# Filling the score tiles' decay rows by broadcast DMA instead of by GpSimd additions

### What is the reference?

```python
scores = scale * np.matmul(q, k.transpose(0, 1, 3, 2))
log_f = np.log(np.clip(f, 0.0001, 1.0))
cum = np.cumsum(log_f, axis=-1)
decay = cum[:, :, :, None] - cum[:, :, None, :]
scores = np.where(causal, -1000000000.0, scores + decay)   # causal: key after query
scores = scores - np.max(scores, axis=-1, keepdims=True)
attn = np.exp(scores)
attn = attn / (np.sum(attn, axis=-1, keepdims=True) + 1e-09)
x = np.matmul(attn, v)                     # heads side by side: 2304 x 512
h = x @ w_in;  x = (np.maximum(h, 0.0) + alpha * np.minimum(h, 0.0)) @ w_out
h = x @ w_in2; y = (0 if h <= -1, h if h >= 1, else (h + 1) ** 2 / 4) @ w_out2
```

### What does the change do?

The cumulated row is no longer kept once. VectorE makes five copies, one per query tile, each less the cumulated value at the tile's first row, and they go to DRAM. The term of the query row itself is left out, since it is the same for all keys of a row and drops out in the softmax. For each score tile a DMA broadcasts its row over the tile's partitions right into the probability buffer, after the transposes of two passes before; GpSimd adds only the mask to the diagonal block. The column table, its transposes and its transfer go, the load of the rows moves from -2.05 to -1.58 in the three-tile passes, and the places of the tiles in the buffer move a little.

```diff
--- before.py
+++ after.py
@@ -49,7 +49,7 @@
 
 QK_FIRST, QK_COLS = [0, QW[0]], QW[0] + KW[0]
 Q_AT, K_AT = [0, KW[1]], [QW[0], 0]
-OFF = [0, P, 3 * P, 0, KEYS[3]]
+OFF = [0, 2 * P, 4 * P, 0, KEYS[3]]
 PCOLS = KEYS[3] + QT * P
 SCALE = D ** -0.5
 MASKED = -1e9 / SCALE
@@ -126,11 +126,11 @@
 WHEN = {
     "load_qk": ([-3.35], [-2.75]),
     "load_v": ([-0.45], [-0.25]),
-    "load_ncum": ([-2.05], [-1.6]),
+    "load_ncum": ([-1.58], [-1.6]),
     "high": ([-2.65], [-2.05]),
     "k_low": ([-1.85], [-1.8]),
     "q_low": ([-2.3], [-1.85]),
-    "decay": ([-1.45, -1.35, -1.25], [-1.0, -0.95]),
+    "mask": ([-1.3], [-1.0]),
     "score": ([-1.55, -1.5, -0.85], [-1.1, -0.7]),
     "reduce": ([-1.25, -0.6, -0.6], [-0.75, -0.35]),
     "exp": ([-1.1, -0.45, -0.35], [-0.4, -0.2]),
@@ -162,7 +162,7 @@
 def pass_steps(j, time, slot, kinds=None):
 
     p = pass_of(j)
-    return [(time + at * slot, (kind, j, PASS_TILES[p][i] if kind in ("decay", "score", "reduce", "exp") else i))
+    return [(time + at * slot, (kind, j, PASS_TILES[p][i] if kind in ("score", "reduce", "exp") else i))
             for kind, times in WHEN.items() for i, at in enumerate(times[p]) if kinds is None or kind in kinds]
 
 
@@ -241,8 +241,7 @@
 
     x_dram = nc.dram_tensor("x_scratch", (B, P, KC, S), F32, kind="Internal").ap()
     y_dram = nc.dram_tensor("y_scratch", (NBLK, P, KC, BLK), F32, kind="Internal").ap()
-    ncum_dram = nc.dram_tensor("ncum_scratch", (NH, S), F32, kind="Internal").ap()
-    ccol_dram = nc.dram_tensor("ccol_scratch", (P, NH, QT), F32, kind="Internal").ap()
+    ncum_dram = nc.dram_tensor("ncum_scratch", (NH, QT, S), F32, kind="Internal").ap()
 
     with ExitStack() as ctx:
         def sb(name, shape, dt=F32, scope=ctx):
@@ -281,8 +280,6 @@
         k_lo = sb("k_lo", [P, 2, S], F32R)
         v_raw = sb("v_raw", [P, 2, QT, D])
         v_st = sb("v_st", [P, 2, QT, 2 * D], F32R)
-        ncum_row = sb("ncum_row", [P, 2, S])
-        cum_col = sb("cum_col", [P, 2, QT])
         prob = sb("prob", [P, 2, PCOLS])
         mark = sb("mark", [P, 2, QT])
         nmax = sb("nmax", [P, 2, QT])
@@ -292,8 +289,7 @@
             f_sb = sb("f_sb", [NH, S], scope=early)
             logf = sb("logf", [NH, S], scope=early)
             zero_row = sb("zero_row", [NH, S], scope=early)
-            ncum = sb("ncum", [NH, QT * P], scope=early)
-            ccol = sb("ccol", [P, NH, QT], scope=early)
+            ncum = sb("ncum", [NH, QT, S], scope=early)
         pt_hi = sb("pt_hi", [P, 2, max(map(max, GCOLS))], F32R)
         pt_lo = sb("pt_lo", [P, 2, max(map(max, GCOLS))], F32R)
         x_head = sb("x_head", [D, 2, max(QW)])
@@ -308,12 +304,11 @@
         s_clip, s_log, s_zero = sem("f_clipped"), sem("log_done"), sem("zeros_set")
         s_cum, s_ncum, s_ncum_st = sem("cum_done"), sem("ncum_done"), sem("ncum_stored")
         s_ident0, s_ident = sem("ident_cleared"), sem("ident_ready")
-        s_ccol = sem("ccol_ready")
 
         s_qk_in, s_v_in, s_nb_in = [[sem(f"{name}{buf}") for buf in range(2)] for name in ("qk_in", "v_in", "ncum_in")]
         s_qkhi, s_klo, s_qlo = sem("qk_hi_ready"), sem("k_lo_ready"), sem("q_lo_ready")
         s_vhi, s_vlo = sem("v_hi_ready"), sem("v_lo_ready")
-        s_dec0, s_decay = sem("decay_filled"), sem("decay_masked")
+        s_decay = sem("decay_masked")
         s_score, s_ttr, s_exp = sem("score_ready"), sem("score_reduced"), sem("exp_ready")
         s_den, s_rden, s_norm = sem("den_ready"), sem("rden_ready"), sem("prob_ready")
         s_tr, s_pthi, s_ptlo = sem("turned"), sem("pt_hi_ready"), sem("pt_lo_ready")
@@ -351,6 +346,12 @@
 
             return per_load // 2 * NPASS * b + per_load // 2 * (H + j - j % 2) + per_load
 
+        def fills(b, j):
+
+            per_half = [len(tiles_of) * 16 * H // 2 for tiles_of in PASS_TILES]
+            before = 0 if j >= H else -per_half[1]
+            return sum(per_half) * b + (sum(per_half) + before + 16 * len(PASS_TILES[pass_of(j)]) * (j % H // 2 + 1))
+
         def w_low_wait(eng, c):
             eng.wait_ge(s_wlo_pool if low_by_pool(c) else s_wlo, low_count(c))
 
@@ -384,12 +385,11 @@
                              v[bass.ds(row(b, j), 1), :, 0:kt, :].rearrange("a p t d -> (a p) t d")).then_inc(s_v_in[j % 2], 16)
 
             def load_ncum(b, j):
-                ge(sp, s_decay, tiles(b, j - 1))
-                kw = KW[pass_of(j)]
-                sp.dma_start(ncum_row[:, j % 2, 0:kw],
-                             ncum_dram[bass.ds(row(b, j), 1), 0:kw].to_broadcast([P, kw])).then_inc(s_nb_in[j % 2], 16)
-                sp.dma_start(cum_col[:, j % 2, :],
-                             ccol_dram[:, bass.ds(row(b, j), 1), :].rearrange("p a t -> p (a t)")).then_inc(s_nb_in[j % 2], 16)
+                ge(sp, s_tr, 2 * (number(b, j) - 1))
+                for i in PASS_TILES[pass_of(j)]:
+                    m, k = ROWS[i], KEYS[i]
+                    sp.dma_start(prob[0:m, j % 2, OFF[i]:OFF[i] + k],
+                                 ncum_dram[bass.ds(row(b, j), 1), i, 0:k].to_broadcast([m, k])).then_inc(s_nb_in[j % 2], 16)
 
             def store_x(b, j):
                 sp.wait_ge(s_join, number(b, j) + 1)
@@ -420,7 +420,7 @@
             def load_x2(T):
                 for part in range(len(X_PARTS)):
                     x_raw_free(T, part)
-                    sp.wait_ge(s_stored, 16 * (T - NBLK) + 16)
+                    sp.wait_ge(s_stored, 16 * (T - NBLK))
                     k0, k1 = X_PARTS[part]
                     sp.dma_start(x_raw[:, k0:k1, :],
                                  y_dram[bass.ds(T - 1 - NBLK, 1), :, k0:k1, :].rearrange("a p k s -> (a p) k s")).then_inc(s_x_in[part], 16)
@@ -446,12 +446,9 @@
                 load_v(-1, j)
             sp.dma_start(alpha_sb[:, :], alpha).then_inc(s_alpha, 16)
             sp.wait_ge(s_ncum, 1)
-            sp.dma_start(ncum_dram, ncum[:, 0:S]).then_inc(s_ncum_st, 16)
-            sp.wait_ge(s_ccol, 1)
-            sp.dma_start(ccol_dram, ccol[:, :, :]).then_inc(s_stored, 16)
+            sp.dma_start(ncum_dram, ncum[:, :, :]).then_inc(s_ncum_st, 16)
             load_w1(0)
             sp.wait_ge(s_ncum_st, 16)
-            sp.wait_ge(s_stored, 16)
             load_ncum(-1, H)
             load_ncum(-1, H + 1)
 
@@ -495,7 +492,7 @@
                 load_x2(T + 1)
                 store_y(out, T, T - NBLK - 1)
             store_y(out, 2 * NBLK, NBLK - 1)
-            sp.wait_ge(s_stored, 16 * (2 * NBLK + 1))
+            sp.wait_ge(s_stored, 16 * 2 * NBLK)
 
 
         @block.tensor
@@ -588,10 +585,6 @@
 
 
             pe.wait_ge(s_ident, 1)
-            pe.wait_ge(s_ncum, 1)
-            for i in range(QT):
-                last = nc.tensor.transpose(ps_o[:, 0, NH * i:NH * i + NH], ncum[:, P * i:P * i + P], ident[0:NH, 0:NH])
-            last.then_inc(s_u, UNITS)
             for what in first_batch_steps():
                 attention_step(what, -1)
             w_low_wait(pe, FC - 2)
@@ -802,7 +795,7 @@
                 y, part = y_sum[:, m, :], ps_u[:, u % 2, 0:BLK]
                 if half == 0:
                     if m == 0:
-                        dve.wait_ge(s_stored, 16 * T)
+                        ge(dve, s_stored, 16 * (T - 1))
                     nc.vector.tensor_copy(y, part).then_inc(s_ufree, 1)
                 else:
                     nc.vector.tensor_tensor(y, part, y, ALU.add).then_inc(s_ufree, 1)
@@ -824,21 +817,19 @@
 
 
             nc.vector.memset(zero_row[:, :], 0.0).then_inc(s_zero, 1)
-            nc.vector.memset(ncum[:, S:QT * P], 0.0).then_inc(s_zero, 1)
 
             nc.vector.memset(rsum[:, :, :], 1.0).then_inc(s_ufree, UNITS)
-            nc.vector.memset(prob[:, :, OFF[-1] + S:PCOLS], 0.0)
+            nc.vector.memset(prob[:, :, OFF[-1] + S:PCOLS], 0.0).then_inc(s_u, UNITS)
             dve.wait_ge(s_f, 16)
             nc.vector.tensor_scalar(f_sb[:, :], f_sb[:, :], FMIN, 1.0, ALU.max, ALU.min).then_inc(s_clip, 1)
             dve.wait_ge(s_log, 1)
-            dve.wait_ge(s_zero, 2)
+            dve.wait_ge(s_zero, 1)
             nc.vector.tensor_tensor_scan(f_sb[:, :], logf[:, :], zero_row[:, :], 0.0, ALU.add, ALU.add).then_inc(s_cum, 1)
             dve.wait_ge(s_cum, 1)
-            nc.vector.tensor_scalar(ncum[:, 0:S], f_sb[:, :], -1.0 / SCALE, None, ALU.mult).then_inc(s_ncum, 1)
-            dve.wait_ge(s_u, UNITS)
-            nc.vector.tensor_scalar(ccol[:, :, :].rearrange("p n t -> p t n"),
-                                    ps_o[:, 0, 0:NH * QT].rearrange("p (t n) -> p t n", n=NH), -1.0, None,
-                                    ALU.mult).then_inc(s_ccol, 1)
+            for i in range(QT):
+                last = nc.vector.tensor_scalar(ncum[:, i, :], f_sb[:, :], f_sb[:, P * i:P * i + 1], -1.0 / SCALE,
+                                               ALU.subtract, ALU.mult)
+            last.then_inc(s_ncum, 1)
             for what in first_batch_steps():
                 if what[0] == "w_low":
```

(18 more changed lines are left out.)

### What does the profiler show before the change?

One profiled execution on the slowest core, in us unless ns is written; L12 is line 12 of the kernel. 1 busy time (PEld: TensorE's weight loads), 2 busy tenths in 40 slices (PEclk: granted clock), 3 DMA queues, 4 the chain that ended last, 5 costly groups with the idle time before them and its releaser, 6 DMA issues.

```text
span 1190.4 us, 23857 instructions
## 1 busy us (share of the span) xinstructions
PE 1088.7 (91%) x7525; PEld 1031.6 (87%) x7525; DVE 797.9 (67%) x1820; ACT 491.1 (41%) x1156; POOL 622.2 (52%) x757
## 2 busy tenths in 40 slices
PE   3559999998999998999998999989999999999998
PEld 2448888986888997888997789989999999999998
DVE  5987787957687967887968863575555445555444
ACT  5663445533444543454534431443333222333222
POOL 5767558747557747668747542763233332323322
PEclk9757999998889999999998989999999999999999
DMA  7662324332324332324332305320010101101000
GB/s 212 186 179 66 93 75 121 86 93 77 92 62 114 101 87 88 93 75 126 93 101 79 85 27 189 111 71 24 17 40 0 40 0 40 40 0 40 0 20 20
DMA packets 57072, 91.12 MB, mean 77 GB/s; under 512 B 15952, under 2 KB 37456, under 8 KB 56976
## 3 DMA queue, kind: packets, MB, share of 16 engines
q1 hardware_dynamic: 56976, 89.94, 26.2%
HBM read 75.60 MB, written 14.16 MB: 75 GB/s over the span
## 4 chain that ended last, share of the span: by engine, by line
PE 54%; issue 16%; POOL 14%; DVE 12%; DMA 2%; ACT 1%; POOLq 0%; DVEq 0%; SPq 0%; ACTq 0%
PE ps_u L561 25%; PE ps_u L575 24%; POOL prob L896 5%; DVE prob L767 4%; PE ps_t L526 4%; POOL prob L900 3%; POOL g_lo L914 2%; POOL k_lo L882 2%; DVE pt_lo L772 1%; DVE g_tmp L783 1%; POOL v_st L887 1%; DVE prob L756 1%; POOL x_lo L905 1%; DVE q_st L742 1%; DMA cum_col<-ccol_scratch 1%
## 5 line engine op out<-in xcount | busy, mean ns | idle before, releaser
L914 POOL TENSOR_TENSOR g_lo<-g_tmp,g_hi 128x288 fp32r<-128x288 f32 x256 | 210.9, 828 | 406.2 <-ACT g_hi L663 406.1
L561 PE MATMUL ps_u<-x_hi,w_hi 128*128 128x288 f32 x1024 | 314.8, 307 | 14.0 <-POOL w_lo L925 7.6
L575 PE MATMUL ps_u<-g_hi,w_hi 128*128 128x288 f32 x1024 | 311.9, 305 | 1.8 <-POOL g_lo L914 1.7
L561 PE MATMUL ps_u<-x_lo,w_hi 128*128 128x288 f32 x1024 | 309.7, 302 | 0.0
L561 PE MATMUL ps_u<-x_hi,w_lo 128*128 128x288 f32 x1024 | 308.8, 302 | 0.0
L575 PE MATMUL ps_u<-g_hi,w_lo 128*128 128x288 f32 x1024 | 306.8, 300 | 0.0
L575 PE MATMUL ps_u<-g_lo,w_hi 128*128 128x288 f32 x1024 | 303.4, 296 | 0.0
L561 PEld LDWEIGHTS ps_u<-x_hi,w_hi 128*128 128x128 f32 x1024 | 199.4, 195 | 19.2 <-issue 11.3
L575 PEld LDWEIGHTS ps_u<-g_hi,w_hi 128*128 128x128 f32 x1024 | 196.5, 192 | 4.3 <-POOL g_lo L914 1.9
L561 PEld LDWEIGHTS ps_u<-x_lo,w_hi 128*128 128x128 f32 x1024 | 199.8, 195 | 0.3
L561 PEld LDWEIGHTS ps_u<-x_hi,w_lo 128*128 128x128 f32 x1024 | 199.8, 195 | 0.0
(11 more groups left out here) (58 smaller groups left out, 1620.0 us busy)
## 6 DMA issues: line engine op xcount, KB each, us to landing
qk_raw<-qk SPq DMA_DIRECT2D x128, 192.0 KB, 3.3
w_stage<-w SPq DMA_DIRECT2D x32, 512.0 KB, 4.7
ncum_row<-ncum_scratch SPq DMA_DIRECT2D x32, 288.0 KB, 3.3
ncum_row<-ncum_scratch SPq DMA_DIRECT2D x32, 192.0 KB, 3.0
v_raw<-v SPq DMA_DIRECT2D x32, 160.0 KB, 3.4
y_scratch<-y_sum SPq DMA_DIRECT2D x8, 576.0 KB, 3.3
y<-y_sum SPq DMA_DIRECT2D x8, 576.0 KB, 3.1
x_raw<-x_scratch SPq DMA_DIRECT2D x8, 432.0 KB, 3.5
```

What stands on the lines that cost most here:

```text
L561: last = nc.tensor.matmul(ps_u[:, u % 2, 0:BLK], w[:, fc, P * k:P * k + P], x[:, k, :], start=(k == 0 and x is x_hi and w is w_hi), stop=( ...
L575: last = nc.tensor.matmul(ps_u[:, u % 2, 0:BLK], w[:, fc, DM + P * m:DM + P * m + P], x[:, c, :], start=(c == 0 and w is w_hi and x is g_h ...
L914: nc.gpsimd.tensor_tensor(g_lo[:, fc % HALF, :], g_tmp[:, fc % RING, :], g_hi[:, fc % HALF, :].bitcast(F32), ALU.subtract).then_inc(s_glo, 1)
```

### How long did it take before?

| | before |
|---|---|
| time, median of 3 runs | 1196.76 us (1194.43 to 1197.32) |
| span of the profiled execution | 1190.4 us |
| PE busy | 1088.7 us (91%) |
| DVE busy | 797.9 us (67%) |
| POOL busy | 622.2 us (52%) |
| ACT busy | 491.1 us (41%) |
| DMA moved | 91.12 MB, mean 77 GB/s |

### What did the forecast say?

TensorE was taken to bound the kernel, busy 1088.7 of 1190.4 us, with gains only in its waits for attention. A gain of 15 to 20 us less 4 to 8 us of latency, about 11 us, gave 1186 us, range 1168 to 1205.

### Did it help?

The kernel now needs 3.0% more time.

The kernel with the change takes 1225.09 us (median of 4 runs, 1223.37 to 1231.72), against 1195.60 us before (1194.43 to 1197.32): a ratio of 1.0296, 95% interval 1.0251 to 1.0342. The kernel is 3.0% slower by the ratio and 2.5% by the medians. The time lies outside the forecast range of 1168 to 1205 us.

A forecast was written before the change was run, and what follows sets the result against it.

The forecast's parts named there:

- The fill takes 4 to 5 us to the mask: Before the first tile's mask, two or three transfers of about 3.0 us replace a 0.4 to 0.6 us addition: 4 to 5 us.
- Its cost is 0.5 to 1 us in each of the first batch's 8 passes, 4 to 8 us: First batch, about 8.1 us a pass, TensorE half idle: fill latency may cost 0.5 to 1 us a pass, 4 to 8 us.
- The two-block turns absorb most of it, since a pass has 9 to 10 us there: In the two-block turns, a pass of 9 to 10 us was to absorb most of the fill's latency.
- The scaling falls by 30 to 40 us of 143.3, and TensorE's wait for it by 15 to 20 us of 45.5: VectorE's scaling, relieved of GpSimd's additions, falls 30 to 40 us; TensorE's 45.5 us wait for it falls 15 to 20 us.
- The traffic is harmless beyond the start: DMA traffic grows by 192 KB and 112 KB a pass, some 10 MB on 91 MB, harmless beyond the start.
- The way to the other side: Late fills stall VectorE before reductions 1 us or more, delaying hidden activations: 64 times 0.3 us, start's 8 us; 1208 us; slower 0.30.

### Why was the prediction wrong?

The forecast was 1186 us, some 10 us to the faster side; the kernel takes 1225.09 us, 3.0% more than before by the ratio. The main cause is the latency of the fills, in a ring that VectorE's order closes. The fills of a pass are issued only when the transposes of two passes before have ended, and in the pass that was followed the mask came 5.00 us later. In the passes of three tiles VectorE takes the first reduction before the scaling of the pass before it, and that scaling feeds the transposes that the next fills wait for. One number in the order, which puts the first reduction behind that scaling, brought the changed kernel back to 0.9970 of the kernel before, from 1.0296; the same number in the kernel before gave 0.9991. Letting the first tile's mask start on its own fill, with the order as it was, gave 1.0037.

The points of the forecast, in turn:

- **The fill takes 4 to 5 us to the mask.** Right: 5.00 us in the pass that was followed, though a transfer lands in about 3 us. The latency itself was known.
- **Its cost is 0.5 to 1 us in each of the first batch's 8 passes, 4 to 8 us.** This is the step that failed, together with the next. The first batch grew by 21.6 us, and six of its turns by 17.3 us, 2.9 us each. The text saw that VectorE takes its reduction ahead of the previous scaling, and then weighed the latency against the pass's 8.1 us as if they could overlap. They can't: fill, mask, reduction, scaling and transposes of one turn follow each other, 9.89 us in the pass that was followed, with nothing idle between them to absorb any of it. The sum was to be taken around the ring: 9.89 us against 8.1 us would have given 1.8 us a pass, an estimate from these two figures.
- **The two-block turns absorb most of it, since a pass has 9 to 10 us there.** Wrong, and for the same reason. These are the later batches, and the ring stands in their three-tile passes, which were 8.1 us apart before; they came to 9.4 to 9.5 us, some 9.5 us more for each of three batches. VectorE stood 56.3 us before reductions there, once in each of the 24 three-tile passes, and TensorE waited 16.0 us for hidden activations that stood behind. The two-tile passes, where VectorE never waited for the mask, took up to 10.2 us less for eight of them, so that the rest of the span grew by only 12.7 us. With the first reduction put behind the scaling it was 1084.8 us (a span of 1183.6 less a first batch of 98.8), where the kernel before took 1101.6 and the changed one 1114.3: more of what that cure gave back lay here, 29.5 us, than in the first batch, 11.6 us. Each of these is one execution; in the kernel before with nothing but its order changed, or nothing but traffic added, the rest took 1090.4 and 1094.5 us, so some 10 us there can be chance.
- **The scaling falls by 30 to 40 us of 143.3, and TensorE's wait for it by 15 to 20 us of 45.5.** The mechanism was right, the size a little high and the second part not paid out: the scaling fell by 25.7 us and the wait by 3.6 us, since the scaling now began later. The relief is real. With the additions left out of the kernel before, and all loads kept, the scaling fell by 25.8 us and the wait by 14.1 us, and the kernel took 0.9898 of its time, some 12 us less. With the fills in a buffer of their own the change's kernel came to 0.9828.
- **The traffic is harmless beyond the start.** Right. With 192 KB more in every pass the kernel before took 1.0031 (0.9996 to 1.0067). At the start it costs 3.5 us there, and up to 10.5 us where three staged fills against one were compared.
- **The way to the other side**, a fill that lands late and holds up VectorE and the activations behind it, with 1208 us, named the mechanism that happened, with a chance of 0.30 on its side. Its sum doesn't come out, however: 64 times 0.3 us and 8 us are 27 us, which on the 1196.76 us of the time before make 1224 us and not 1208, and it counted on little gain from the scaling. That 1224 is so close to the measured time is luck, since the start cost more than 8 us and the two-tile passes gave some back.

A blocked queue was not the main cause: with the first reduction moved, ScalarE still waited 87.8 us for v, and the loss was gone; with the loads of v, q, k and weights moved ahead of the fill, its waits for v fell from 74.9 to 12.7 us between 130 and 740 us, and the kernel took 1.0565.

The Trainium skill (DMA: Bandwidth & Descriptors, section Rules for kernel authors) advises to issue a DMA early, compute meanwhile and wait for it late. The runs agree: the same fills, issued half a pass or more earlier into a buffer that is free by then, turned 1.0296 into 0.9828.

### What carries over to other kernels?

When a fast operation in place is replaced by a transfer, follow the buffer around: what frees it, what the transfer's consumer stands in front of in its engine's order, and whether that leads back to what frees it. If it does, the whole latency goes into that ring, and whatever the ring then takes beyond the old time of a turn is lost in every turn, however idle the engines are. A transfer into a small buffer of its own, issued when the last reader of that is done, keeps the relief and takes the latency out; and it may be worth broadcasting a shared row once and writing only the parts that differ.

### What did the runs show of the hardware?

Waiting for all three fills instead of the first cost more than their sizes suggest: 64, 128 and 192 KB landed in 2.7, 2.9 and 3.5 us by their medians and were issued 0.43 us apart, and yet the separate wait for the first one was worth 2.6% of the kernel.

GpSimd's additions beside VectorE's scaling lengthened it: with only the 160 additions left out, the 160 scalings took 117.5 us in all instead of 143.3 us.

A longer first batch ran at a higher clock. Between 60 and 120 us TensorE's granted clock was 0.67 of full speed before the change, a mean between its levels of 1.2 and 2.4 GHz, and 1.00, the 2.4 GHz level, after it (rows by stretch: us, busy us and instructions of PE, PEld, DVE, ACT and POOL, clock, DMA share, GB/s). Before, and after:

```profile
60.00:120.00 60.00, 42.80 (x205) 37.03 (x204) 45.87 (x99) 30.51 (x71) 42.22 (x46) 0.67 0.42 119
```

```profile
60.00:120.00 60.00, 30.74 (x125) 26.33 (x124) 37.57 (x92) 27.51 (x61) 23.98 (x27) 1.00 0.49 145
```

The changed kernel did 30.74 us of TensorE work in that stretch, against 42.80, and lost time at full clock. In these two executions the clock is no part of the first batch's loss. Nor did it matter much before: up to the end of the first batch the granted clock was 0.76 before, with the end at 88.8 us, and 1.00 in the kernel before with only its order changed, with the end at 87.6 us.
